# Rest rows of k and v in both halves of the partitions, and the rest steps of k'v side by side in two PSUM banks

**Profiler page.** One profiled execution on the slowest core, in us unless ns is written; L12 is line 12 of the kernel. 1 busy time (PEld: TensorE's weight loads), 2 busy tenths in 40 slices (PEclk: granted clock), 3 DMA queues, 4 the chain that ended last, 5 costly groups with the idle time before them and its releaser, 6 DMA issues.

```text
span 776.0 us, 15174 instructions
## 1 busy us (share of the span) xinstructions
PE 768.7 (99%) x5594; PEld 694.7 (90%) x5594; DVE 630.0 (81%) x1332; ACT 436.7 (56%) x807; POOL 30.2 (4%) x40
## 2 busy tenths in 40 slices
PE   8999999999999999999999999999999999999997
PEld 7679899898989989799999898999989899898986
DVE  3879887879888888779889798597977979589791
ACT  3666353554536364543647677475665757567562
POOL 4343000000000000000000000000000000000000
PEclk9999999999999999999999999999999999999999
DMA  9972967684444345223483102131220312103102
GB/s 317 320 261 53 387 193 300 215 283 171 126 156 134 138 160 179 92 63 126 183 337 108 55 9 107 61 108 55 75 87 14 106 54 106 54 14 107 54 0 68
DMA packets 36747, 105.53 MB, mean 136 GB/s; under 512 B 2930, under 2 KB 9298, under 8 KB 31444
## 3 DMA queue, kind: packets, MB, share of 16 engines
q1 hardware_dynamic: 34628, 94.29, 35.5%
q10 hardware_dynamic: 2064, 10.50, 3.5%
HBM read 70.30 MB, written 34.47 MB: 135 GB/s over the span
## 4 chain that ended last, share of the span: by engine, by line
PE 97%; DMA 1%; SPq 0%; ACT 0%; issue 0%; DVE 0%
PE ps L823 25%; PE ps L815 23%; PE ps L558 20%; PE ps L584 11%; PE ps L625 7%; PE ps L509 3%; PE ps L525 2%; PE ps L591 2%; PE ps L741 2%; DMA kv_raw<-kv_main_dram 1%; PE ps L535 1%; PE ps L729 0%; SPq L367 0%; PE ps L548 0%; SPq L368 0%
## 5 line engine op out<-in xcount | busy, mean ns | idle before, releaser
L823 PE MATMUL ps<-w_in_split,v_hg_split 128*128 128x512 f32 x832 | 194.8, 390 | 0.0
L823 PEld LDWEIGHTS ps<-w_in_split,v_hg_split 128*128 128x128 f32 x832 | 155.8, 188 | 32.1
L558 PE MATMUL ps<-w_sp_split,v_hg_split 128*128 128x288 f32 x896 | 120.1, 295 | 0.0
L558 PEld LDWEIGHTS ps<-w_sp_split,v_hg_split 128*128 128x128 f32 x896 | 119.3, 188 | 0.0
L584 PE MATMUL ps<-w_in_split,x_operand_split 128*128 128x512 f32 x384 | 91.0, 391 | 0.1
L584 PEld LDWEIGHTS ps<-w_in_split,x_operand_split 128*128 128x128 f32 x384 | 71.4, 188 | 15.9 <-issue 1.4
L1840 DVE TENSOR_TENSOR h_and_sums<-h_and_sums,ps 128x288 f32<-128x288 f32 x160 | 68.7, 451 | 7.5 <-PE ps L815 7.2
L1840 DVE TENSOR_TENSOR h_and_sums<-work,ps 128x288 f32<-128x288 f32 x64 | 28.4, 451 | 47.4 <-PE ps L815 47.4
L815 PE MATMUL ps<-x_operand_split,w_combined 128*128 128x288 f32 x384 | 61.6, 295 | 0.0
L1284 ACT ACTIVATE h_and_sums<-h_and_sums 128x576 f32<-128x576 f32 x64 | 43.4, 678 | 29.9 <-DVE h_and_sums L1840 29.1
L815 PE MATMUL ps<-operand_more_split,w_combined_more 128*128 128x288 f32 x384 | 56.4, 295 | 0.0
(11 more groups left out here) (155 smaller groups left out, 1218.5 us busy)
## 6 DMA issues: line engine op xcount, KB each, us to landing
kv_raw<-kv_main_dram SPq DMA_DIRECT2D x8, 2048.0 KB, 9.4
q_raw<-q_T_dram SPq DMA_DIRECT2D x8, 1152.0 KB, 6.7
operand_scratch<-t_then_s SPq DMA_DIRECT2D x8, 1152.0 KB, 4.5
operand_raw<-operand_scratch SPq DMA_DIRECT2D x8, 1152.0 KB, 5.5
sq_then_r<-r_scratch SPq DMA_DIRECT2D x14, 576.0 KB, 6.3
operand_scratch<-work SPq DMA_DIRECT2D x24, 288.0 KB, 2.7
operand_more_raw<-operand_scratch SPq DMA_DIRECT2D x8, 864.0 KB, 7.3
w_out_split_scratch<-v_hg_split ACTq DMA_DIRECT2D x2, 2048.0 KB, 9.3
```

What stands on the lines that cost most here:

```text
L558: last = pe.matmul(pair[bank][:, c, :], st, mo[:, c * HALF:(c + 1) * HALF], start=(n == 0), stop=(n == len(steps) - 1))
L823: last = pe.matmul(PS[:, ROW_BANK[i], :], x, wout2[:, w, F_ORDER[e], :], start=(e == 0 and n == 0), stop=(e == FT - 1 and n == len(PASSES) ...
```

**Timings so far.**

- median of 3 runs: 777.34 us (777.19 to 778.39)
- the profiled execution's own time: 777.97 us
- its span: 776.0 us
- PE (TensorE matmul) busy: 768.7 us, 99%
- PEld (weight load, overlaps PE) busy: 694.7 us, 90%
- DVE (VectorE) / ACT (ScalarE) busy: 630.0 us, 81% / 436.7 us, 56%
- chain that ended last: PE 97%, DMA 1%
- k'v matmuls (L509): 640 records, 20.4 us busy, 2% of the chain
- granted TensorE clock: 1.000
- DMA queues, first 19 us of the span: about 320 GB/s

**Reference program.**

```python
# q, k, v: (8 batches, 8 heads, 576 rows, 64)
kv = np.einsum('bhsd,bhse->bhde', k, v)
out = np.einsum('bhsd,bhde->bhse', q, kv)
rms = np.sqrt(np.mean(out * out, axis=-1, keepdims=True) + 1e-06)
x = out / rms * g_norm                       # (8, 576, 512) after the heads are put together
u, v2 = split(relu(x @ w_in))                # 512 columns each
gated = u * (w_spatial @ normalise(v2) + b_spatial)
x2 = gated @ w_out
h = relu(x2 @ w_in2)
out = (h * sigmoid(conv3(h))) @ w_out2
```

**Patch.** The 64 rest rows of k and v are loaded twice, into partitions 0 to 63 and 64 to 127, in place of one load and a zero fill. In k'v the even and the odd pair m write to two different banks; their last step (j = FULL) contracts over 64 rows, the even pair from the lower and the odd pair from the upper half, and the four matmuls of a pair of pairs follow each other. The copies of the result read both banks. For batch 0 the order of loads is changed: the rest comes after the main part. Waits are moved to suit the banks: the wait for the copies of k'v now stands before the third u product (batch 0), the first u product (batches 1 and 2) or the first fast product.

```diff
-KV_LOADS = 2
-FILLS = 15
+FILLS = 14
-KV_BANK, SSQ_BANK, R_BANK, O_BANK = 5, 4, 4, [6, 4, 6, 4]
+SSQ_BANK, R_BANK, O_BANK = 4, 4, [6, 4, 6, 4]
+def kv_banks(a):
+    return (2, 5) if isinstance(a, int) and a == 2 else (5, 7)
...
+        def kv_pairs(a, rows):
+            even, odd = kv_banks(a)
+            return PS[rows, even:odd + 1:odd - even, 0:2 * D].rearrange("p a (q e) -> p a q e", q=2)
+        def kvd_pairs(rows, c):
+            return kvd[rows, :, c, :].rearrange("p (q a) e -> p a q e", a=2)
...
+            def load_kv_rest(a):
+                for r in (0, REST):
+                    sp.dma_start(KV[r:r + REST, :, FULL, :], kv_rest_dram[a]).then_inc(s_kvr_in, DMA)
             def load_kv(a):
                 sp.dma_start(KV[:, :, 0:FULL, :], kv_main_dram[a]).then_inc(s_kv_in, DMA)
-                sp.dma_start(KV[0:REST, :, FULL, :], kv_rest_dram[a]).then_inc(s_kv_in, DMA)
+                load_kv_rest(a)
...
             load_w0(0)
             load_w0(1)
-            sp.dma_start(KV[0:REST, :, FULL, :], kv_rest_dram[0]).then_inc(s_kv_in, DMA)
             load_w0(2)
-            sp.dma_start(KV[:, :, 0:FULL, :], kv_main_dram[0]).then_inc(s_kv_in, DMA)
+            load_kv(0)
             load_w0(3)
...
-            fills = [(KV[REST:P, :, FULL, :], 0.0), (sel[:, :, :], 0.0), (selT[:, :, :], 0.0)]
+            fills = [(sel[:, :, :], 0.0), (selT[:, :, :], 0.0)]
...
             def kv_product(a):
-                pe.wait_ge(s_kv_in, (a + 1) * KV_LOADS * DMA)
-                for m in range(MT):
-                    for j in range(NT):
-                        for c in range(CH):
-                            n = slice((m * CH + c) * D, (m * CH + c + 1) * D)
-                            last = pe.matmul(PS[c * D:(c + 1) * D, KV_BANK, m * D:(m + 1) * D], KV[:, 0, j, n], KV[:, 1, j, n],
-                                             start=(j == 0), stop=(j == NT - 1))
+                pe.wait_ge(s_kv_in, (a + 1) * DMA)
+                def heads(m, j, r):
+                    for c in range(CH):
+                        n = slice((m * CH + c) * D, (m * CH + c + 1) * D)
+                        last = pe.matmul(PS[c * D:(c + 1) * D, kv_banks(a)[m % 2], (m // 2) * D:(m // 2 + 1) * D], KV[r, 0, j, n], KV[r, 1, j, n],
+                                         start=(j == 0), stop=(j == FULL))
+                    return last
+                for q in range(MT // 2):
+                    for m in (2 * q, 2 * q + 1):
+                        for j in range(FULL):
+                            heads(m, j, slice(0, P))
+                    if q == 0:
+                        pe.wait_ge(s_kvr_in, (a + 1) * 2 * DMA)
+                    for m in (2 * q, 2 * q + 1):
+                        last = heads(m, FULL, slice((m % 2) * REST, (m % 2 + 1) * REST))
                 last.then_inc(s_kv, 1)
...
                     if ahead and i == (2 if fast else 3):
                         square_sum(b + 1)
                         if two_ahead:
+                            pe.wait_ge(s_vr, b * NT + 3)
                             kv_product(b + 2)
...
                 if fast:
                     for g, k in PAIR_ORDER:
+                        if two_ahead and (g, k) == PAIR_ORDER[0]:
+                            pe.wait_ge(s_kvd0, b + 3)
+                            pe.wait_ge(s_kvd1, b + 3)
                         fast_product(b, g, k)
                 else:
                     for m in range(MT):
-                        if m == 3 and two_ahead:
+                        if two_ahead and m == (2 if first else 0):
                             pe.wait_ge(s_kvd0, b + 3)
                             pe.wait_ge(s_kvd1, b + 3)
                         u_product(b, m, ahead, visit)
```

More of the change, by code:

```diff
@@ L265, in build @@
             sem, ("s_sp_in", "s_sp_hi", "s_sp_lo", "s_b_in", "s_b_hi", "s_b"))
-        s_kv_in, s_q_in, s_kv, s_kvd0, s_kvd1 = map(sem, ("s_kv_in", "s_q_in", "s_kv", "s_kvd0", "s_kvd1"))
+        s_kv_in, s_kvr_in, s_q_in, s_kv, s_kvd0, s_kvd1 = map(sem, ("s_kv_in", "s_kvr_in", "s_q_in", "s_kv", "s_kvd0", "s_kvd1"))
         s_o, s_oc, s_sq, s_ssq, s_ms, s_std, s_nr, s_r = map(
@@ L627, in fast_product, with spatial_ready @@
                 last.then_inc(s_up, 1)
-            def spatial_ready(b, m, ahead, two_ahead, fast):
+            def spatial_ready(b, m, ahead, fast):
                 if m == 0 and not fast:
@@ L636, in spatial_ready @@
                             pe.wait_ge(s_ms, b + 2)
-                        if two_ahead:
-                            pe.wait_ge(s_kvd0, b + 3)
-                            pe.wait_ge(s_kvd1, b + 3)
                     elif m == 1:
@@ L650, in spatial_ready, with spatial_product @@
                         pe.wait_ge(s_ur, plain_u(b) + (1, 2, 4)[m])
-            def spatial_product(b, m, ahead, two_ahead, fast):
-                spatial_ready(b, m, ahead, two_ahead, fast)
+            def spatial_product(b, m, ahead, fast):
+                spatial_ready(b, m, ahead, fast)
                 d = slice(m * P, (m + 1) * P)
@@ L721, in body @@
                 for m in range(MT):
-                    spatial_product(b, m, ahead, two_ahead, fast)
+                    spatial_product(b, m, ahead, fast)
             def w_product0(j, i):
@@ L863, in kv_copy @@
                     for half in (0, 1):
-                        last = act.activation(kvd[half * D:(half + 1) * D, :, c, :],
-                                              PS[c * D:(c + 1) * D, KV_BANK, 0:MT * D].rearrange("p (m e) -> p m e", m=MT), ACT.Copy)
+                        last = act.activation(kvd_pairs(slice(half * D, (half + 1) * D), c), kv_pairs(a, slice(c * D, (c + 1) * D)), ACT.Copy)
                     last.then_inc(done, 1)
@@ L1399, in kv_copy @@
                 for half in (0, 1):
-                    last = dve.tensor_copy(kvd[half * D:(half + 1) * D, :, 1, :],
-                                           PS[D:P, KV_BANK, 0:MT * D].rearrange("p (m e) -> p m e", m=MT))
+                    last = dve.tensor_copy(kvd_pairs(slice(half * D, (half + 1) * D), 1), kv_pairs(a, slice(D, P)))
                 last.then_inc(s_kvd1, 1)
```

**Estimate beforehand.** It took TensorE to bound the kernel where the change acts, and loads to bound the prologue. Terms of 0.3 + 0.7 + 0.4 = +1.4 us, less a little for slack, gave 778.5 us, range 776.5 to 780.5.

**Effect.** The edit hardly moved the run time (+0.50%).

The kernel with the change takes 781.80 us (median of 6 runs, 781.40 to 783.08); the kernel before, beside it, 777.77 us (777.19 to 778.64). The ratio is 1.0050, with a 95% interval of 1.0039 to 1.0060: slower by about 4.0 us. The profiled execution took 781.67 us, with a span of 779.8 us in place of 776.0 us.

The account below looks back on a forecast made before the run.

Parts of the forecast that it names:

- weights that come later in the prologue: Prologue, bound by loads: the last w_out part stands behind 256 KB more of k and v, about 0.7 us late at 320 GB/s.
- changes of tile shape in k'v: k'v of batches 1 and 3 to 7: entering and leaving the 64-row shape twice per batch, about +0.3 us together after the gain.
- an early wait in batch 0: Third u product of batch 0 needs VectorE's copy ending at 67.05 us: about 0.3 us, with the wake-up 0.4 us, lost.
- The gain from rest steps side by side: k'v product: rest matmuls in separate row bands take half their time of about 0.5 us, a gain of 0.25 us per batch.
- an estimated 0.1 us for each of three extra switches: k'v product: three extra switches of tile shape per batch at 0.1 us each, 0.3 us against the gain.
- Less a little for what later slack takes back: Whole kernel: later slack recovers a little of the summed +1.4 us; no separate size given.
- The strongest way named to the other side: k'v: switches cost 0.2 us each, seven products lose 2 us more, 780.5 us; slower was given chance 0.38.

**Why the prediction was wrong.**

The prediction was 778.5 us, no change, with a range of 776.5 to 780.5 us; the kernel took 781.8 us against 777.8 us. It added three losses: weights that come later in the prologue, changes of tile shape in k'v, and an early wait in batch 0. These were the right three, all with the right sign, and the first two were far too small. On the chain of waits they measured 1.8, 1.6 and 0.3 us of the 3.8 us by which the span grew.

**The late prologue was the largest loss, and was put at 0.7 us in place of 1.8 us.** The step was: the last weights stand behind 256 KB more, and 256 KB at 320 GB/s take 0.7 us (by these two figures it is 0.8 us). It counted bytes at the mean rate of the loads. The main cause of the slowdown is that the two rest loads of batch 0, one added and one moved, write only 64 of the 128 partitions each and now stand directly ahead of weights that TensorE waits for. While they ran, the DMA moved 285 and 248 GB/s in place of 409 and 405, and the last weights came 1.4 us later. Behind them q of batch 0 came late too, a wait of 0.34 us that the prediction didn't have. The first product limited by TensorE alone started at 27.45 us in place of 25.62 us. With the same bytes in the same place, but every transfer writing all 128 partitions, it started at 25.36 us (one transfer) and 25.31 us (two), the DMA moved 393 and 440 GB/s with the one and 393 and 437 GB/s with the two, and the kernel with one such transfer took 779.8 us. In four traces with two narrow loads in that place the product started at 27.00 to 28.23 us, in four with wide ones at 25.05 to 25.36 us. In the kernel before, with its one narrow load replaced by two in the new place and no zero fill, the time was 780.2 us against 778.1 us; with one in the new place it was 778.5 us, with two in the old place 778.8 us.

The sum could have been made from the profile before: the stretch from 6 to 8 us, with its one rest load, moved 187 GB/s while the next ones moved 373 and 418. An estimate by these rates: one more load of 256 KB takes 1.4 us at 187 GB/s and not 0.8 us, and 1.4 us is what the weights were late. In part that may be chance, since two narrow loads in the old place cost 0.7 us by the median.

The Trainium skill, page "SBUF — State Buffer", section "Door 1: The DMA port swizzle", says that DMA bandwidth depends on how many of the 16 SBUF ports the partitions of a transfer reach, and that adding 64 to the partition is what changes to the other port of a cluster. By that rule a transfer into partitions 0 to 63 has half the ports, and the traces agree: with narrow loads in the new place the stretches from 12 to 16 us moved 206 to 311 GB/s, with wide ones 386 to 443 GB/s.

**The k'v products were put at +0.05 us each and took +0.23 us: seven of them, 1.6 us.** The gain from rest steps side by side was put at 0.25 us and was right: four rest matmuls start within 20 ns of each other, and eight rounds of 58 ns become four rounds, 0.23 us less. The step that failed is "an estimated 0.1 us for each of three extra switches" of tile shape. A change of shape costs about 0.1 us before its first round, and also leaves the second round 107 ns behind the first in place of 58 ns, on the way in and on the way out: 0.15 us each, 0.46 us for three. So a second group of 64-row steps costs 0.3 us by itself: the product takes 2.41 us with one group at the end and 2.71 us with two, 2.33 us with one group right behind another 64-row product and 2.64 us with two. With the 64-row steps taken over 128 rows again, in the same banks and order, it took 2.48 us as before. The row of 0.35 us of idle weight load had shown that a change of shape is dear; taking less than a third of it without a measured round was the mistake.

The Trainium skill, page "TensorEngine Tiling (Array Packing)", section "Key Properties", says that changing the tiling mode, not just the tile, drains TensorE. The delays of 158 and 168 ns at each entry and exit, where rounds otherwise come at 58 ns, agree.

**The early wait in batch 0 was put at 0.4 us and cost 0.3 us.** The third u product of that batch now waits for VectorE's copy of k'v of batch 2. By the chain the u and spatial products of that batch took 28.06 us in place of 27.77 us, and moving the copy ahead of one normalisation brought back 27.77 us. By the times of whole runs this is too small to be seen (781.89 us with the copy moved, 781.80 us without).

**"Less a little for what later slack takes back" was wrong**: TensorE is the chain from the prologue to the end. With k'v of batch 0 and its loads as before the change the kernel took 779.75 us, 2.05 us less, so that the prologue's loss stays in the total in full. The strongest way named to the other side, 780.5 us by switches of 0.2 us, had the right mechanism for the products, overstated their price of 0.15 us, and still fell short, since it left the prologue at 0.7 us.

What stays open: one narrow load in the new place cost 1.4 us in a kernel with the new banks and waits (779.9 us against 778.5 us on one chip), and 0.4 us in the kernel before, with the same sequence of transfers. So how much of the prologue's loss is the place and how much the added load isn't shown; that it is gone when the transfers write all 128 partitions is.

**What to carry to other kernels.**

Before a load is put ahead of one that the first engine waits for, look at how many partitions it writes, and read the rate of a stretch in which such a load runs, not the mean: twice the bytes over 128 partitions (rest rows and 64 zero rows) cost no time here, while two loads into 64 partitions each, ahead of the last weights, cost 2 us. Small tiles side by side pay only where they need few changes of shape of their own: put them as one group, best next to work that has that shape already. In this kernel that, in batches 3 to 7 and with a load of batch 0 for all 128 partitions, gave 776.5 us, 0.9984 of before (0.9975 to 0.9993), out of an idea that cost 4 us where it was put first.

**What the runs showed of the hardware.**

- While a load into 64 partitions runs, the other transfers slow down too. From 11.5 to 17.5 us the kernel with the change moved 512 packets of 2 KB, 256 of them rest rows, and 319 took over 120 ns; with one narrow load there were 380, 128 of them rest rows, and 232 took over 120 ns. So at least 63 and 104 of the slow packets were of other loads. Where all transfers wrote 128 partitions none did (median 84 ns).
- fp32 matmuls of 64x64 tiles on four quadrants start 6 to 7 ns apart. A round of four follows the round before it at 58 ns, as a round of two 128x64 tiles does, but only from the third round of a shape on (158, 107, 58 and 59 ns in a group of four rounds).
